# Routed experts after pooled attention on one core: y's last places filled behind the second expert's weights, and the third group's list rows scattered from attention's sixteenth step on at most

### What does this kernel compute?

```python
k_p = k.reshape(B, H, Sp, pool, D).mean(axis=3)      # pool = 8, S = 576, B = 4, H = 8, D = 64
v_p = v.reshape(B, H, Sp, pool, D).mean(axis=3)
attn = softmax(scale * q @ k_p.T)
x = (attn @ v_p)  as [2304, 512]

noisy_logits = x @ w_gate + log1p(exp(x @ w_noise)) * noise
top2 = np.argpartition(-noisy_logits, 2, axis=1)[:, :2]      # of 8 experts, weights top2_w
for e in range(8):
    h = np.maximum(x[mask] @ w1[e], 0.0)                     # 512 -> 1024
    out[mask] += top2_w[mask, k, None] * (h @ w2[e])         # 1024 -> 512

p = domain_probs / domain_probs.sum(-1)
for e in range(4):
    out2 += p[:, e:e + 1] * (np.maximum(x2 @ w1b[e], 0.0) @ w2b[e])
```

### What does the change do?

On SP, the four loads of the second expert's pieces are taken out of the loop and put ahead of the two fills; the loop now starts with the third expert. On ACT, the wait for the fills moves from before tile group 1 to before tile group 4, for which the loop is parted in two. On POOL, the waits for `x_ps` are for 16 at most: in the third group tiles 10 and 11 no longer wait for 17 and 18, and groups 3 to 5 wait for 16 where they waited for 18.

```diff
             load_raw(2, 0, 2, 1)
             load_raw(3, 0, 3, 1)
+            for r in range(4):
+                load_raw(4 + r, 1, r, 2 + r // 2)
 
             for i, (first, end) in enumerate(((DONE_TILES - 6, DONE_TILES + 2), (DONE_TILES + 2, TILES_B))):
                 sp.dma_start(y_sorted[first * P:end * P, :],
                              w1[i].rearrange("a (b d) -> (a b) d", d=D)[0:(end - first) * P, :]).then_inc(y_filled, 16)
-            with sp.Fori(1, EXPERTS) as e:
+            with sp.Fori(2, EXPERTS) as e:
                 for r in range(4):
                     load_raw(4 * e + r, e, r, 2 * e + r // 2)
@@
                 for t in range(first, end):
 
-                    pool.wait_ge(x_ps, min(end + 3 + t - first, NT))
+                    pool.wait_ge(x_ps, min(end + 3 + t - first, NT - 2))
                     for kk in range(2):
@@
             for u in range(UNROLL_B):
                 b_step(0, u, start=True)
+            with act.Fori(1, 4) as g:
+                for u in range(UNROLL_B):
+                    b_step(g, u)
             act.wait_ge(y_filled, 32)
-            with act.Fori(1, SURE_GROUPS - 1) as g:
+            with act.Fori(4, SURE_GROUPS - 1) as g:
                 for u in range(UNROLL_B):
                     b_step(g, u)
```

### What does the profiler show before the change?

One profiled execution on the slowest core, in us unless ns is written; L12 is line 12 of the kernel. 1 busy time (PEld: TensorE's weight loads), 2 busy tenths in 40 slices (PEclk: granted clock), 3 DMA queues, 4 the chain that ended last, 5 costly groups with the idle time before them and its releaser, 6 DMA issues.

```text
span 1416.7 us, 22026 instructions
## 1 busy us (share of the span) xinstructions
PE 1348.5 (95%) x6985; PEld 1186.7 (84%) x6986; DVE 700.4 (49%) x1292; ACT 394.0 (28%) x736; POOL 693.4 (49%) x464
## 2 busy tenths in 40 slices
PE   5992999999999999999999999999999999999997
PEld 4992788888888888878789889899899899989986
DVE  4786422222121222315876685855555655555564
ACT  2561212122212221413343443422222222222210
POOL 1244398274462928397877676442333222233202
PEclk9995999999999999999999999999999999999999
DMA  9948233252333426212323232210011000000002
GB/s 248 282 166 334 75 128 127 84 163 74 131 99 104 134 70 210 84 60 89 99 75 105 90 104 74 82 53 31 30 45 44 30 30 30 30 30 30 14 0 89
DMA packets 63604, 133.71 MB, mean 94 GB/s; under 512 B 5496, under 2 KB 23048, under 8 KB 63448
## 3 DMA queue, kind: packets, MB, share of 16 engines
q1 hardware_dynamic: 43320, 84.69, 18.5%
q0 software_dynamic: 8272, 26.49, 5.8%
q10 hardware_dynamic: 11952, 21.76, 4.7%
HBM read 108.22 MB, written 30.74 MB: 98 GB/s over the span
## 4 chain that ended last, share of the span: by engine, by line
PE 50%; DVE 2%; issue 1%; ACT 0%; DVEq 0%; ACTq 0%
PE banks L1025 26%; PE banks L998 23%; DVE hD L1809 1%; DVE acc L1852 0%; PE banks L984 0%; DVE block_sums L1826 0%; ACT hD L1337 0%; DVE acc L1855 0%; DVE block_sums L1832 0%; DVE x_ops L1805 0%; ACT acc L1227 0%; DVE block_sums L1823 0%; DVE x_sums L1786 0%; ACT unit_w L1359 0%; DVE block_sums L1820 0%
## 5 line engine op out<-in xcount | busy, mean ns | idle before, releaser
L1025 PE MATMUL banks<-unit_w,hD 128*128 128x512 f32 x1728 | 404.7, 391 | 3.2 <-DVE acc L1852 2.5
L1025 PEld LDWEIGHTS banks<-unit_w,hD 128*128 128x128 f32 x1728 | 322.2, 188 | 73.0 <-DVE acc L1852 7.1
L998 PE MATMUL banks<-x_ops,unit_w_hi 128*128 128x384 f32 x1344 | 342.3, 335 | 5.9 <-issue 2.6
L998 PEld LDWEIGHTS banks<-x_ops,unit_w_hi 128*128 128x128 f32 x1344 | 243.3, 188 | 11.5 <-issue 5.4
L1852 DVE SCALAR_TENSOR_TENSOR acc<-banks,sorted_record,acc 128x512 f32<-128x512 f32 x270 | 200.5, 748 | 104.4 <-PE banks L1025 101.5
L878 PE MATMUL banks<-expert_w,xT 128*128 (+1 forms) x960 | 230.7, 396 | 1.5 <-DVE xT L1588 1.5
L533 POOL TENSOR_TENSOR unit_w_lo<-raw_weights,unit_w_hi 128x512 fp32r<-128x512 f32 (+1 forms) x60 | 63.1, 1072 | 339.4 <-ACT unit_w_hi L1353 339.3
L904 PE MATMUL banks<-expert_w,hT 128*128 (+1 forms) x960 | 226.3, 392 | 2.7 <-issue 2.7
L998 PE MATMUL banks<-x_ops,unit_w_lo 128*128 128x384 f32 x672 | 225.1, 335 | 0.0
L904 PEld LDWEIGHTS banks<-expert_w,hT 128*128 128x128 f32 x960 | 181.2, 189 | 40.6 <-issue 3.0
L878 PEld LDWEIGHTS banks<-expert_w,xT 128*128 128x128 f32 x960 | 178.4, 189 | 38.5 <-issue 2.2
(11 more groups left out here) (232 smaller groups left out, 1278.0 us busy)
## 6 DMA issues: line engine op xcount, KB each, us to landing
raw_weights<-in_w SPq DMA_DIRECT2D x32, 1024.0 KB
raw_weights<-in_w1b SPq DMA_DIRECT2D x32, 512.0 KB
raw_weights<-in_w2b SPq DMA_DIRECT2D x32, 512.0 KB, 3.3
x_rows<-x_sorted ACTq DMA_DIRECT2D x43, 256.0 KB, 2.7
y_sorted<-y_rows ACTq DMA_DIRECT2D x40, 256.0 KB
qT<-in_q SPq DMA_DIRECT2D x3, 1152.0 KB, 23.0
kv_half<-in_k SPq DMA_DIRECT2D x5, 576.0 KB, 12.7
kv_half<-in_v SPq DMA_DIRECT2D x5, 576.0 KB, 12.3
```

Of the source, the lines that this page charges most:

```text
L998: mm = pe.matmul(dst[:, 0:HALF], (w1h, w1l)[st][par][:, b, c, :], x2o[blk][:, a, mv, c, :], start=(first and t == 0), stop=(t == 5), skip_ ...
L1025: mm = pe.matmul(bank[5 + t % 3][:, :], hD[:, buf, st, c, P * t:P * t + P], w2o[par][:, mv, D * c:D * c + D], start=(n == 0), stop=(n == 3 ...
```

### What were the times without the change?

| | before |
|---|---|
| median of the runs | 1414.99 us |
| the profiled execution's own time | 1418.43 us |
| its span | 1416.7 us |
| PE busy | 1348.5 us, 95% |
| DVE, ACT, POOL busy | 49%, 28%, 49% |
| mean TensorE clock granted | 0.982 |
| moved by DMA | 133.71 MB |

### What did the forecast say?

PE bounds the kernel; its 10.1 us wait for the first tile's rows was to shrink. POOL 0.3, landing 4.7 and load 1.8, less 1.1 for DVE's order, give 5.7: 1415.0 to 1409.3 us, range 1405.5 to 1413.5.

### Faster or slower?

The kernel needs nearly the same time, 0.4% less.

The changed kernel takes **1406.28 us** (median of 10 runs, 1403.9 to 1411.73), the kernel before 1411.67 us in the same rounds (10 runs, 1409.82 to 1416.44). The ratio is 0.996, with a 95% interval of 0.995 to 0.997: 5.6 us less, between 4.2 and 7.1. The forecast was 1409.3 us, which is 5.7 us under the 1414.99 of the three runs shown. The gain was met; the level was not, since further runs of the kernel before lie 3 us lower than those three.

A forecast was written before the change was run, and what follows sets the result against it.

The forecast's parts named there:

- So it is the fills, ahead of the second expert's piece 0, that keep them full until the last scatter.: DMA engines, about 122 to 136 us: the fills' 3.93 MB, 9.6 us of all engines, keep them busy.
- The last issue is at 127.1: POOL's last scatter: fewer waits for PE let it be issued at 127.1 instead of 127.40, winning 0.3 us.
- The last scatter should then land as the quiet ones do: Last scatter: without the fills it lands in 4.0 us instead of 8.7, winning 4.7; bounds 3.7 and 9.0.
- the second rival: DVE's late starts between 117 and 130 us, 4.6 us in all, would go; gain 6.8 us; chance 0.20.
- The load of tile 0's rows in 3.0 us.: ACT's load of the first tile's rows: 3.0 us instead of 4.8, winning 1.8; bounds 2.4 and 4.8.
- What is late next: DVE: DVE before the first product: the tokens' order starts the rest part at 137.4, not 136.3, taking back 1.1 us.
- The sum.: Up to the first product: 0.3 (POOL), 4.7 (landing) and 1.8 (load), less 1.1 for DVE's order, make 5.7 us.
- I leave the 7.27.: PE's first product: it still takes 7.27 us, beginning at the lower clock after PE's rest and ending higher.
- The fills' new place costs nothing.: SP, fills at about 186.3 and 187.3: the third expert's pieces have cover of 16 us, then 13; no loss.
- the mixed case, 0.08: Second expert's piece 3 lands late, mixed with the fills: loss 5.3 to 8.7 us, priced at 1417; chance 0.08.
- DVE's chain gets shorter too (0.20).: DVE before the first tile: late starts go, the load sets the start, gain 6.8 us, 1408.2; chance 0.20.
- The scatter's landing is its own affair (0.13).: Last scatter: twelve scatters' own backlog keeps landing at 7 to 9 us; gain 3.8 or less, 1412.5; chance 0.13.

The follow-up runs named there:

- e8: The kernel before, unchanged, run and profiled a second time; 1411.82 us, ratio 0.9989.
- e1: The changed kernel with the scatters' waits for `x_ps` as before, up to 18; 1405.89 us, ratio 0.9948 to the kernel before.
- e2: The kernel before with only the change's scatter waits, fills at their old place; 1412.86 us, ratio 0.9994.
- e5: The changed kernel with the fills issued behind the third expert's four pieces as well; 1406.62 us, ratio 0.9952 to the kernel before.
- e6: The changed kernel with each fill also written to a second, unread tensor at the new place; 1414.92 us, ratio 1.0014 to the kernel before.
- e9: The kernel before with the second expert's piece 1 held until tile 0's rows are in; 1410.02 us, ratio 0.9986.
- e4: The kernel before with the change's scatter waits and the fills, at their old place, read from SBUF instead of HBM; 1410.24 us, ratio 0.9983.
- e3: The changed kernel with the second expert's piece 1 held until tile 0's rows are in; 1405.57 us, ratio 0.994 to the kernel before.
- e7: The changed kernel with the first fill (8 tiles, 2.1 MB) back at its old place; 1407.08 us, ratio 0.9959 to the kernel before.

### Why was the prediction right, step by step?

Held against e8, whose anchor is at the same time as the changed kernel's, the account closes up to the first product. The last scatter is issued 0.2 us earlier, its landing shrinks by 4.9, the load of the rows takes 2.8 us in both, and the first product starts 5.2 us earlier (33.89 to 28.73). It runs 0.5 us shorter (8.17 to 7.71), so it is done 5.6 us earlier. The difference of the medians is 5.4, and 5.6 by the ratio. The two profiled executions themselves differ by 2.5 us only (1412.4 and 1409.9): the changed kernel's takes 3.0 us longer behind the first product. PE's waits for `acc` in the second mixture are 1.3 of it (3.9 for 2.6); the rest was not looked for. Spans of single executions do not tell a gain of this size.

- *"So it is the fills, ahead of the second expert's piece 0, that keep them full until the last scatter."* Right as to the cause: e1 has the whole gain, e2 none. But the last scatter does not wait for the fills themselves, as *"a scatter today does wait for the fills' earlier writes"* has it: in e8 they had landed 3.8 us before its issue. What holds it up are the pieces and scatters that they had pushed back.
- *"The last issue is at 127.1", 0.3 us won on POOL.* Right: 0.2 in e2 and in the change, against e8.
- *"The last scatter should then land as the quiet ones do"; "I take 4.0, since nothing but scatters is in flight at 127 us."* **This step failed**: 5.9. Piece 1 is issued with the last scatter, not 5 us behind it. I had read its time of issue off one profile and not asked what releases it. It is a split on DVE, and that one was late by the gaps that the second rival was about. With piece 1 held back the landing is 2.7, so 4.0 fits neither state.
- *The load of tile 0's rows in 3.0 us.* 2.8.
- *"What is late next: DVE"; the order's last copy sets the rest part and takes 1.1 us back.* **This failed too.** The order is done at 22.1 us and the load sets the rest part at 27.9. The late starts of DVE that put the order at 27.0 in the first profile don't come back in any of the later ones. The prediction had named this as a sign of being wrong (an order that ends earlier than 137): counted from the anchor it ended where 132.4 was in the first profile. PE's wait, foretold near 4 us, was 10.2.
- *The sum.* 5.7 us, measured 5.6. That they are so near is luck. The forecast put the rest part at 27.1 us from the anchor, and it came at 27.9: the landing was 1.9 longer and the last issue 0.3 later than forecast, the load 0.2 shorter, and the wait for the order, 1.1, wasn't there. So against the first profile the rest part won 4.9 us, not 5.7. The other 0.7 are not in the forecast: e8 has the rest part 0.3 later than the first profile (33.05 for 32.79), and the first product was 0.5 shorter than e8's. Held against e8 term by term, the landing gave 4.9 where 4.7 was forecast, the load nothing where 1.8 was, and the order took nothing back where 1.1 was.
- *"I leave the 7.27."* The product takes 7.1 to 8.6 us in these profiles; that is a spread of 1.4 us on every such sum.
- *The fills' new place costs nothing.* Right in sum (e5), and piece 3, issued first, landed in 6.2 us: that rival (the mixed case, 0.08) did not happen. The Trainium skill (DMA: Bandwidth & Descriptors, Queues, rings and completion order) has the engines take one ring's descriptors in ring order, and the 6.2 us agree. But *"The rows of later tiles are loaded two tiles (24 us) before their turn"* was wrong: the cover is 17.9 us, and those loads, in another queue, are what a larger fill hits first (e6), not the weights that POOL splits, which I had priced.
- *DVE's chain gets shorter too (0.20).* It was shorter, and the load did set the start, but not by the change: e8, e9, e2 and e4 have the fills at the old place and no gaps. Its price of 6.8 was not reached, since the landing took 5.9 us and not 4.0.
- *The scatter's landing is its own affair (0.13).* No: 2.7 us behind the same run of scatters (e3).

The time of 1406.28 lies in the range (1405.5 to 1413.5), and the median moved by 0.4%, less than the 0.5% that the prediction took for the least that can be told from no change; the interval excludes no change all the same. The level was missed by 3 us, because the three runs shown of before, at 1414.99, lie above the 1411.67 to 1413.26 that all later rounds gave.

### What carries over to other kernels?

A transfer that nobody waits for still costs, even if it has itself landed before the last transfer of a critical step is issued, as long as the engines have not worked off what it pushed back. So add up what is issued ahead of that moment, in every queue, against what the engines can move by then, and ask of each transfer what releases it, since it moves when its releaser does. Compare two profiles from an anchor ahead of the change, and before you rest a term on a gap that appears in one profile, take a second profile of the kernel before. And when volume is moved to a quiet place, look at the shortest cover there, which may be a small load in another queue.

### What did the runs show of the hardware?

- The time to landing of a 262 KB indirect scatter counted what the engines had to do ahead of and beside it: 2.7 us with nothing but scatters (e3), 5.9 with a 1 MB load issued in the same moment, 8.4 behind the backlog of 3.93 MB of copies that had landed 3.6 us before its issue (e9), 10.8 to 12.1 with both (e8, e2). Behind 2.1 MB of copies with the 1 MB load beside it, it was 6.1 (e7).
- A 256 KB load on ACT's queue landed in 5.0 to 8.8 us beside 3.93 MB of copies from HBM to HBM that SP had issued, and in up to 23.8 us beside twice as much (e6).
- Executions of one kernel differ by 6.6 us in the first 110 us (anchor at 110.30 and 103.66 for the same code). In the first profile of before the granted clock was 0.83 from 20 to 40 us and 0.91 from 60 to 80; in the changed kernel's it was 0.91 and 1.00. How the two hang together was not tried.
- The granted clock is at the lower level in two places behind PE's rest: in the first part of the first tile's product (0.50 from 132.5 to 136.5 us in the changed kernel) and again in the second tile's (0.50 from 144 to 146). Holding piece 1 won 2.8 us at the first product's end, and the second product gave back 0.2 to 0.3 of it against the changed kernel (7.24 and 7.30 for 7.04 us). The kernel before had 7.29 in e8 and 5.74 in its first profile; in e1, e5, e6, e7 and e9 it was 5.7 to 5.8 us, without this dip. What decides it stays open.
